# Two chained expert layers on one core: the differences of token blocks move from GpSimd to VectorE and the splits around the layer boundary are reordered

**Profile.** The page is one execution under the profiler, slowest core; times in us unless marked ns, Lnnn a source line. Parts: engine busy times, 40 slices in busy tenths (PEclk is TensorE's granted clock), DMA queues, the critical chain, the costliest instruction groups (busy, mean ns, idle before and its releaser), DMA issues. The chain is left out here.

```text
span 832.6 us, 12820 instructions
## 1 busy us (share of the span) xinstructions
PE 808.8 (97%) x4990; PEld 786.2 (94%) x4990; DVE 505.1 (61%) x573; ACT 417.4 (50%) x686; POOL 350.7 (42%) x329
## 2 busy tenths in 40 slices
PE   9999999999999999999999599999999899999998
PEld 8679999899999999999999599999999899999998
DVE  4966566532233587768788953333333689678763
ACT  4976665654345453534365454444444535454431
POOL 6867697665455600000125766667775300000000
PEclk9999999999999999999999899999999999999999
DMA  8947686564646895454630036666659897745843
GB/s 195 205 106 236 190 252 185 179 217 152 218 153 211 285 399 209 185 194 186 212 142 26 1 133 225 215 208 206 207 195 358 292 407 233 236 173 192 237 122 77
DMA packets 127804, 167.63 MB, mean 201 GB/s; under 512 B 56576, under 2 KB 116736, under 8 KB 122752
## 3 DMA queue, kind: packets, MB, share of 16 engines
q1 hardware_dynamic: 81640, 155.89, 54.8%
q10 hardware_dynamic: 46104, 10.92, 6.1%
HBM read 96.01 MB, written 70.78 MB: 200 GB/s over the span
## 5 line engine op out<-in xcount | busy, mean ns | idle before, releaser
L1738 PE MATMUL ps<-xs,Tm 128*128 128x384 f32 x1968 | 343.7, 335 | 5.1 <-DVE xs L1316 5.1
L1738 PEld LDWEIGHTS ps<-xs,Tm 128*128 128x128 f32 x1968 | 342.3, 188 | 6.0 <-issue 3.6
L1662 PE MATMUL ps<-xs,W 128*128 128x384 f32 x1152 | 207.7, 337 | 1.1 <-POOL W L765 1.1
L1662 PEld LDWEIGHTS ps<-xs,W 128*128 128x128 f32 x1152 | 198.5, 188 | 6.2 <-issue 4.1
L993 ACT ACTIVATE xs<-ops 128x768 fp32r<-128x768 f32 (+1 forms) x149 | 112.3, 824 | 160.8 <-PE ps L1738 160.8
L1316 DVE TENSOR_TENSOR xs<-ops,xs 128x768 fp32r<-128x768 f32 (+1 forms) x149 | 134.7, 964 | 0.0
L777 POOL TENSOR_TENSOR ops<-ops 128x384 f32<-128x384 f32 x48 | 62.6, 1304 | 144.1 <-DVE ops L1360 80.7
L1678 PE MATMUL ps<-Xo_t,Wo 128*128 128x384 f32 x576 | 110.1, 338 | 10.4 <-DVE u L1381 7.5
L1678 PEld LDWEIGHTS ps<-Xo_t,Wo 128*128 128x128 f32 x576 | 102.1, 191 | 11.7 <-DVE u L1381 8.1
L1360 DVE SCALAR_TENSOR_TENSOR ops<-ps,t_a 128x768 f32<-128x768 f32 x48 | 45.9, 956 | 99.5 <-ACT t_a L1011 98.6
L1009 ACT ACTIVATE t_a<-ps 128x768 f32<-128x768 f32 x48 | 39.0, 813 | 92.5 <-PE ps L1662 92.5
(11 more groups left out here) (107 smaller groups left out, 769.8 us busy)
## 6 DMA issues: line engine op xcount, KB each, us to landing
gops<-ops SPq DMA_DIRECT2D x48, 1344.0 KB, 6.0
ops<-gops SPq DMA_DIRECT2D x36, 1536.0 KB, 6.5
w_raw<-in_moe_w_in_dram SPq DMA_DIRECT2D x16, 512.0 KB, 7.0
t_raw<-in_moe_w_out_dram SPq DMA_DIRECT2D x6, 1024.0 KB, 10.8
X<-gops SPq DMA_DIRECT2D x11, 384.0 KB, 6.7
out_dram<-y_out ACTq DMA_DIRECT2D x88, 48.0 KB, 2.2
X<-gops SPq DMA_DIRECT2D x3, 1152.0 KB, 9.0
k_raw<-in_k_dram SPq DMA_DIRECT2D x8, 288.0 KB
```

Source lines behind the costliest of these rows:

```text
L1662: last = mm(banks[:, tb, :], W[:, slot, part, c, f * P:(f + 1) * P], x[:, x_part, at:at + TB], start=c == 0 and s == 0, stop=c == KC - 1 a ...
L1738: last = mm(banks[:, d, :], t[:, part, j, d * P:(d + 1) * P], g[:, g_part, at * TB:(at + 1) * TB], start=at == 0 and s == 0, stop=at == JJ ...
```

**Starting point.**

| | before |
|---|---|
| device time, median of 3 (range) | 847.8 us (846.43 to 847.95) |
| profiled execution: its own time | 834.45 us |
| profiled execution: span of the trace | 832.6 us |
| TensorE (PE) matmul busy | 808.8 us, 97% |
| VectorE (DVE) / ScalarE (ACT) / GpSimd (POOL) busy | 505.1 / 417.4 / 350.7 us |
| TensorE idle at L1678 (quads), released by VectorE u L1381 | 7.5 us in 2 waits, longest 6.0 |
| TensorE idle at L1738 (output products), released by VectorE xs L1316 | 5.1 us in 3 waits, longest 3.3 |
| mean granted TensorE clock | 0.993 |

**Computes.**

```python
def _moe_ref(x, w_in, w_out):
    h = x @ w_in
    neg = h <= -1.0
    pos = h >= 1.0
    g = np.where(pos, h, np.where(neg, 0.0, (h + 1.0) ** 2 / 4.0))
    return (g @ w_out).astype(np.float32)

def _moe2_ref(x, w_in, w_out):
    h = x @ w_in
    g = np.maximum(h, 0.0) + np.log1p(np.exp(-np.abs(h)))
    return (g @ w_out).astype(np.float32)

# reference: attention over q, k, v (4 x 8 heads x 576 x 64, keys and values
# pooled by 8) gives x with 2304 tokens x 512; then
#   x = _moe_ref(x, moe_w_in 512x2048, moe_w_out 2048x512)
#   return _moe2_ref(x, moe2_w_in 512x2048, moe2_w_out 2048x512)
```

**Change tried.** The 12 differences of token blocks (`block_sum`) are made on VectorE, interleaved with the splits, where GpSimd made them. The order of splits and differences is another, and some operands have other places in memory. First-tile differences and splits stand two product steps earlier, and so do the first weights' loads and splits (splits by two, loads by five). The softplus table is loaded by a one-column activation before the quads. The sums of the weight blocks stay on GpSimd for column blocks 0 and 1 and are made on VectorE from block 2 on. The tiles go 0, 1, 2 in every row of quads and 1, 2, 0 in the last one, instead of back and forth; layer 1's output products take the tiles in that last order. Their first operands are loaded in two halves for each tile, and the first split of the output matrix and of the first piece stand earlier. The conditions in front of the ScalarE splits are adapted to the new order; they are left out below, with renames.

```diff
-SPLITS = ((0, B22), (0, B11), (0, T1), (0, T3), (0, B21), (0, T4), (0, T2),
-          (1, B11), (1, T1), (1, T4), (1, T2), (2, T1), (1, B21), (1, T3), (1, B22),
-          (2, B11), (2, T4), (2, T2), (2, T3), (2, B21), (2, B22))
+SPLITS = ((0, B11), (0, T1), (0, B22), (0, T2), (0, B21), (1, B11), (0, T3), (0, T4), (1, T2), (1, B21), (1, T3),
+          (1, T1), (1, T4), (1, B22), (2, B11), (2, T2), (2, B21), (2, T3), (2, T1), (2, T4), (2, B22))
-SUMS = ((0, T1), (0, T3), (0, T2), (0, T4), (1, T1), (1, T2), (1, T4), (2, T1), (2, T2), (1, T3), (2, T3), (2, T4))
+SUMS = ((0, T1), (0, T3), (0, T2), (0, T4), (1, T1), (1, T2), (1, T4), (1, T3), (2, T1), (2, T2), (2, T4), (2, T3))
-SNAKE = tuple((j, i) for j in range(JJ) for i in (range(NT) if j % 2 == 0 else range(NT - 1, -1, -1)))
+ROWS_OF_TILES = ((0, 1, 2),) * (JJ - 1) + ((1, 2, 0),)
+SEQUENCE = tuple((j, i) for j in range(JJ) for i in ROWS_OF_TILES[j])
...
-                 (1, B21): ("xs1", 0), (1, T3): ("xs1", 1), (1, B22): ("xs1", 2), (2, T3): ("xs1", 3),
-                 (2, T1): ("X", 0), (2, T2): ("X", 1), (2, T4): ("X", 2), (2, B11): ("X", 3),
-                 (2, B22): ("X", 4), (2, B21): ("X", 5)}
+                 (1, B22): ("X", 2), (1, B21): ("X", 3), (1, T3): ("X", 0),
+                 (2, B11): ("xs1", 0), (2, T1): ("xs1", 1), (2, T4): ("xs1", 2), (2, T2): ("xs1", 3),
+                 (2, B22): ("X", 4), (2, B21): ("X", 5), (2, T3): ("X", 1)}
         Xo, Xo_sum = {}, {}
         for (i, op), (region, n) in CELLS.items():
             offset = at_of[region] + n * CELL
...
@@ -621,16 +623,16 @@
                 sp.dma_start(x_flat(i)[:, 2 * piece:2 * piece + 2, :], gops[0][0, i, :, 2 * piece:2 * piece + 2, :]
                              ).then_inc(first_loaded[piece], 16)
 
-            def load_tile_first(i, last):
-
-                stored = range(JJ - 2) if not last else (JJ - 2,)
-                for j in stored:
-                    u = use_of(1, SNAKE.index((j, i)))
-                    sp.wait_ge(ops_stored[slot_of(u)], 16 * stores_until(u))
-                sp.wait_ge(*quads_done(SNAKE.index((JJ - 1, NT - 1)) + 1))
-                rows = slice(stored[0], stored[-1] + 1)
-                sp.dma_start(x_flat(i)[:, rows, :], gops[1][0, i, :, rows, :]
-                             ).then_inc((tile_last if last else tile_first)[i], 16)
+            def load_tile_first(i):
+
+                at = ROWS_OF_TILES[JJ - 1].index(i)
+                sp.wait_ge(*quads_done(QUADS - NT + 1 + min(at, 1)))
+                for rows, loaded in ((range(JJ // 2), tile_first), (range(JJ // 2, JJ - 1), tile_last)):
+                    for j in rows:
+                        u = use_of(1, SEQUENCE.index((j, i)))
+                        sp.wait_ge(ops_stored[slot_of(u)], 16 * stores_until(u))
+                    data = slice(rows[0], rows[-1] + 1)
+                    sp.dma_start(x_flat(i)[:, data, :], gops[1][0, i, :, data, :]).then_inc(loaded[i], 16)
 
 
             for u in range(PAIRS):
@@ -665,19 +667,18 @@
                 load_ops(0, m)
                 if m == NT + SLOTS - 1:
                     load_raw(0, 2)
-                if m in (STEPS - 4, STEPS - 3):
-                    load_second_weights(m - STEPS + 4)
+                if m in (4 * NT, 4 * NT + 1):
+                    load_second_weights(m - 4 * NT)
             for q in range(QUADS):
                 if q % NT == 0 and q // NT + 2 < JJ:
                     load_second_weights(q // NT + 2)
                 if q == QUADS - 4:
                     load_b11(1)
                 if q == QUADS - 3:
-                    load_tile_first(2, False)
-                    for i in (1, 0):
-                        load_tile_first(i, False)
-                        load_tile_first(i, True)
-                    load_tile_first(2, True)
+                    load_tile_first(ROWS_OF_TILES[JJ - 1][0])
+                if q == QUADS - 2:
+                    load_tile_first(ROWS_OF_TILES[JJ - 1][1])
+                    load_tile_first(ROWS_OF_TILES[JJ - 1][2])
                 store_ops(1, q)
                 if q == QUADS - 2:
                     load_raw(1, 0)
...
@@ -799,31 +800,6 @@
             pool_keys(FIRST)
             pool.wait_ge(*fill_done(0, PIECES - 1))
             pool_values(FIRST)
-            def block_sum(i, op):
-
-                if (i, op) in ((0, T1), (0, T3)):
...
-                nc.gpsimd.tensor_tensor(Xo_sum[i, op][:, :, :], one[:, :, :], two[:, :, :], ALU.subtract
-                                        ).then_inc(sum_made, 1)
-
             def weight_sums(j):
 
                 raw, s = w_raw[:, j % 2, :, :], Wo_sum[j % 2]
...
             weight_sums(0)
-            for i, op in SUMS:
-                block_sum(i, op)
-                if (i, op) == (2, T3):
-                    weight_sums(1)
+            weight_sums(1)
             for q in range(QUADS):
                 s_sums(1, q)
-                if q % NT == NT - 1 and (q + 1) // NT + 1 < JJ:
-                    weight_sums((q + 1) // NT + 1)
 
 
         @block.scalar
...
@@ -1136,54 +1106,57 @@
                 if m >= 2 and i == 0 and p + 1 < PRODUCTS:
                     hi_t(layer, p + 1)
 
+            def split_blocks_hi(first, last):
+
+                for n in range(SPLIT_AT[first] - 1, SPLIT_AT[last]):
+                    split_block_hi(*SPLITS[n])
+
             for m in range(1, STEPS):
                 step_work(0, m)
-                if m == STEPS - 3:
-                    split_weights_hi(0, 0)
-                    split_weights_hi(0, 1)
-                if m == STEPS - 2:
-                    for n in range(SPLIT_AT[0, T3]):
-                        split_block_hi(*SPLITS[n])
-                    split_weights_hi(0, 2)
-            for n in range(SPLIT_AT[0, T3], SPLIT_AT[2, T1]):
-                split_block_hi(*SPLITS[n])
+                if m == 5 * NT + 1:
+                    for group in range(len(W_GROUPS)):
+                        split_weights_hi(0, group)
+                if m == 6 * NT:
+                    split_blocks_hi((0, B11), (0, T1))
+                if m == 6 * NT + 1:
+                    split_blocks_hi((0, B22), (0, T2))
+            split_blocks_hi((0, B21), (0, T4))
+            nc.scalar.activation(u2[0][:, 0:1], ident[:, 0:1], ACT.Softplus).then_inc(table_ready, 1)
+            act.wait_ge(table_ready, 1)
+            split_blocks_hi((1, T2), (1, B21))
             for q in range(QUADS):
                 seed(q)
+                if q == 0:
+                    split_blocks_hi((1, T3), (1, T1))
                 if q == 2:
-                    split_block_hi(2, B22)
-                    split_weights_hi(1, 0)
-                    split_weights_hi(1, 1)
-                    split_weights_hi(1, 2)
-                if q == 0:
-                    for x in ((1, B21), (1, T3)):
-                        split_block_hi(*x)
-                if q == 1:
-                    split_block_hi(2, T4)
+                    split_blocks_hi((2, T2), (2, B21))
                 if q:
                     softplus(q - 1, G12, g_block(q - 1, G12), h22_made)
                     softplus(q - 1, G22, bank_b(q - 1), p4_done)
                 copy_u2(q)
-                if q == 0:
-                    split_block_hi(1, B22)
                 if q == 1:
-                    split_block_hi(2, T2)
+                    split_weights_hi(1, 0)
+                    split_weights_hi(1, 1)
+                if q == 2:
+                    split_block_hi(2, T3)
+                if q:
+                    softplus(q - 1, G11, g_block(q - 1, G11), h12_made)
                 if q == QUADS - 1:
                     fill_hi_piece(fill_of(1, NT), 0)
-                if q:
-                    softplus(q - 1, G11, g_block(q - 1, G11), h12_made)
                 softplus(q, G21, bank_a(q), p2_done)
                 if q == 0:
-                    split_block_hi(2, B11)
+                    split_blocks_hi((1, T4), (2, B11))
                 if q == 1:
-                    for x in ((2, T3), (2, B21)):
-                        split_block_hi(*x)
+                    split_weights_hi(1, 2)
+                if q == 2:
+                    split_blocks_hi((2, T1), (2, B22))
                 j, at = q // NT + 1, q % NT
                 if at == 0 and 1 < j < JJ:
                     split_weights_hi(j, 0)
                     split_weights_hi(j, 1)
                 elif at == 1 and 1 < j < JJ:
                     split_weights_hi(j, 2)
-                if q == QUADS - 2:
+                if q == QUADS - 3:
                     hi_t(1, 0)
             fill_hi_piece(fill_of(1, NT), 1)
             softplus(QUADS - 1, G12, g_block(QUADS - 1, G12), h22_made)
...
@@ -1397,17 +1370,56 @@
 
                 n = SPLIT_AT[i, op]
                 dve.wait_ge(split_hi, n)
-                if op == T2:
-                    dve.wait_ge(sum_made, SUM_AT[i, T4])
-                elif op == T1:
```

(163 more changed lines are left out.)

4 lines of the change are left out of this document (removed).

**Estimate beforehand.** TensorE was taken to bound the kernel nearly everywhere, so only its idle and slowed time could be won. Terms -7.5 - 1.5 - 4.3 + 2.4 = -10.9 us gave 837 us, range 833.5 to 842.5.

**After the run.** New time over old: 1.013, so slower.

The change makes the kernel slower: ratio 1.013 to the kernel before, 95% interval 1.0113 to 1.0147, 20 executions of each. Some executions of either kernel show a lower TensorE clock in their first tenth and take 12 to 17 us more, among them the three behind the 847.8 us of before and the profiled execution after (span 854.5 us), so the ratio leaves them out and stages are compared from the first quad's matmul on. The medians of the others are 832.6 us before and 843.8 us after. The forecast of 837 us from 847.8 was a ratio of 0.987; it came out on the other side.

What follows compares the result with a forecast made beforehand.

Steps and rivals of the forecast that it cites:

- The price of the weight sums: Weight sums on VectorE, six places before a copy TensorE needs: 1.6 us work each, charged 0.4 us, 2.4 us slower.
- The early first split: Output products' start: first loads and splits one quad earlier remove the 3.34 us wait and most slowness, 3.3 + 1.0 us.
- The start of layer 1: First quads: 12 differences moved to VectorE cut TensorE's 10.4 us idle to 3 us, 7.5 us won, plus 1.5 us clock.
- clock term: Start of layer 1: 53 matmuls take 11.04 us at clock 0.83 instead of about 9.2; 1.5 us comes back.
- The strongest way to end slower: VectorE serial bottleneck over first three quads, weight sums costing full 1.6 us six times: about 852 us; slower given 0.06.

**Why the prediction was wrong.**

The change made the kernel slower by 1.3% (ratio 1.013, 1.0113 to 1.0147) where 1.3% faster was forecast. The main cause is the weight sums on VectorE: at six places, once in each row of three quads, they delay a copy out of PSUM that TensorE needs for its next product. A row takes 23.8 us where it took 21.8, so 6 x 1.95 = 11.7 us. Put alone into the kernel before, this part made it 1.56% slower (ratio 1.0156, 1.0103 to 1.0209); with it alone taken out of the changed kernel the ratio was 0.9976 (0.9953 to 1.0).

**The price of the weight sums, the step that failed.** The forecast took 1.6 us of work (four sums of 0.41 us) in each of six places, said that VectorE has slack there, and charged 0.4 us each, 2.4 us in all. They cost 1.95 us each, 11.7 us in all. Two things were wrong with the charge.

- The durations were taken from VectorE running alone. At this place GpSimd starts its own sums 0.7 us after VectorE starts, from then on they overlap, and the last sum takes 1.12 instead of 0.42 us and the 512-wide split behind it 1.50 instead of 0.69 us. From the first sum's start to the copy behind them there are 4.7 us (511.20 to 515.92).
- The "slack" stood without a measured gap; the only numbers given for VectorE in this stage were busy shares. What counts is the time from VectorE's first sum to the moment when TensorE wants the copy. TensorE had nothing left to do at 514.85 us (516.52 less 1.67), and its matmul starts 0.60 us behind the copy's start, so the copy had to start by 514.25 us, 3.05 us behind the first sum. The sums and splits took 2.4 us to that point with GpSimd held back, which fits, and 4.7 us beside it, which is 1.67 us too long.

That this work stalls TensorE only in contention with GpSimd was shown by holding GpSimd's sums back until the copy was done: with VectorE's sums and their place unchanged, the last sum took 0.43 us, the six waits vanished, and the kernel (with the first split of the output matrix a quad later) ran at 0.9914 of the time before (0.9886 to 0.9942). The Trainium skill, page "SBUF — State Buffer", section "SBUF: two separate sides", says that the two engines share one pair of ports, taken as a lock for a whole instruction, also by a VectorE operation with two operands in SBUF, while the other blocks. The trace agrees: beside GpSimd's sums only VectorE operations with two SBUF operands got longer, while the copy from PSUM took 0.54 to 0.56 us with or without GpSimd.

**The early first split, a second failed step.** The forecast credited 3.3 + 1.0 us for standing loads and splits one quad earlier. It looked at the readers and not at when the transfer lands that they read. The 3.3 us wait before the first output product did go. But the split of the output matrix reads a transfer that the queue issues only behind the store of quad 19, at 644.98 us; it landed at 653.5, and ScalarE, in program order, waited 5.8 us for it with the seed of quad 22 (the last but one) behind it. TensorE then idled 4.63 us and ran its next 6 matmuls in 1.93 us instead of 1.20 us. What the rest of the quads lost beyond the weight sums is 2.6 us (14.3 less 11.7; 0.6 of it is a stretch of lower clock at its start), where 4.3 us less had been forecast; with the weight sums on GpSimd and the same early split it was 2.3 us. In the kernel before, the early split alone cost 0.92% (ratio 1.0092, stages 6.3 us longer). With the transfer issued one store earlier and the weight sums on GpSimd, the credit was real: neither wait, and the rest of the quads took 156.8 us where the kernel before takes 161.4 us, 4.5 us less.

**The start of layer 1, right in mechanism and too large.** The forecast took 12 differences and 12 splits at some 0.9 us each on VectorE and credited 7.5 us of idle and 1.5 us of clock. Idle fell from 10.4 to 5.5 us (4.9 us), and the first three quads took 31.2 instead of 35.8 us, 4.6 us won. Of the clock term nothing came in the profiled execution: before, 12 matmuls behind the 6.0 us wait took 3.71 us where 2.37 are usual behind a wait, 1.3 us too long; after, 6 took 2.26 instead of 1.30 us and 12 took 2.88 instead of 2.24 us, 1.6 too long. In the version with the first split back on ScalarE alone no matmuls were slow there, and 5.5 us were won. The gain needs the move to VectorE: with the 12 differences back on GpSimd, and order and places in memory as in the change, the first three quads took 36.4 us again. Whether the move alone, in the old order, would do was not run. On GpSimd the differences take 2.4 us each and VectorE's splits beside them 1.79 us; on VectorE 0.95 to 1.11 us and 1.12 us. How much of the gain is the faster difference and how much the faster split was not separated. What kept 5.5 us of idle where 3 were expected stays open: 4.8 us of it are five waits for VectorE's splits, of tokens and of weights. The forecast used the contention of the two engines for this gain and left it out of the price of the weight sums.

**The strongest way to end slower** had been named as VectorE becoming the bottleneck of the first three quads, plus the full 1.6 us at six places. The first half did not occur. The second half did, at 1.95 us each, near the 1.6 us in number but by another mechanism: the 1.6 us of work cost no wait by themselves, and the loss comes from the contention.

Sum as measured: -4.6 at the start, +11.7 for the weight sums, +2.6 for the rest, above all the early split, 9.7 us in all, of 11.3 us between the medians. Forecast were -9.0, +2.4 and -4.3.

**What to carry to other kernels.**

Before work moves to an engine with idle time, find the operation in that engine's order which the bottleneck engine waits for next, and compare the gap in front of it with the work at contended durations, those of operations that already run beside the other engine. An operation that is moved earlier in an in-order engine takes everything behind it along into its wait: look up when its transfer is issued and lands first, and move that too. Where the work must stay in a short gap, holding the other engine's own operations back for that time can be enough: here it took six waits of 1.67 us away. Splitting the change by its parts paid here: the start of layer 1 with the block differences on VectorE gave the gain, the weight sums and the early split took more than it back, and with weight sums on GpSimd and the transfer one store earlier the kernel ran at 0.9891 of the time before (0.987 to 0.9912).

**What the runs showed of the hardware that was not expected.**

- One VectorE sum of 128x256 with both operands in SBUF took 0.42 to 0.43 us with GpSimd idle and 1.12 us with it running, a factor of 2.7, while a copy of 128x384 from PSUM stayed at 0.55 us. Where GpSimd's sum of 1.24 us started first (511.92 us), VectorE's sum from 512.32 us ended at 513.44 us, 0.28 us behind GpSimd's.
- GpSimd slows as well, and less: its first sum of a quad took 1.01 to 1.02 us where no VectorE operation with two SBUF operands ran beside it, and 1.24 us beside the weight sums.
